# Attention, a mixing block and two feed-forward blocks on one core: three orders of work changed where the mixing loop hands over

## The chip, the cores and the metric

The kernel runs on one NeuronCore of a Trainium2 chip. The core has five engines, each with an instruction queue of its own that it works off strictly in order: TensorE (PE, matrix multiply), VectorE (DVE), ScalarE (ACT), GpSimd (POOL) and SyncE (SP, which here starts the transfers). They meet only through semaphores: an instruction waits until a counter has reached a value, and raises another when it is done. The metric is the time of one execution on the device in microseconds (us), the median of several.

## The reference

```python
def _attn_ref(q, k, v, centroids):            # per head: queries and keys of one cluster see each other
    ...
    mask = q_assign[:, :, :, None] == k_assign[:, :, None, :]
    scores = np.where(mask, scale * np.matmul(q, k.transpose(0, 1, 3, 2)), -1000000000.0)
    ...
    return np.matmul(attn, v)
def _moe_ref(x, U, V, w_ch1, w_ch2):
    xt = x.transpose(0, 2, 1)
    h = xt @ U @ V                            # mixing along the sequence, rank 32
    u = x + h.transpose(0, 2, 1)
    ch = np.maximum(u @ w_ch1, 0.0) @ w_ch2
    return u + ch
def _moe2_ref(x, w_in, conv_w, w_out):
    h = np.maximum(x @ w_in, 0.0)
    ...                                       # conv_out: three taps along the sequence
    return h * (1.0 / (1.0 + np.exp(-conv_out))) @ w_out
```

Batch 2, 8 heads, 768 tokens, head size 64, so a model width of 512; the hidden widths are 2048 and 1024. The three functions run one after the other.

## The kernel before

All large products are made with fp32 operands split in two parts, a rounded high part (`hi`, made by ScalarE) and the rest (`lo`, the value less its high part, made by VectorE or GpSimd), as three products: hi·hi, hi·lo, lo·hi. A tile that PE multiplies therefore passes through ScalarE first and through VectorE or GpSimd next.

**Attention** (up to about 270 us) runs over 16 heads. Its last period already starts the mixing: `mix_cross(0)`, `mix_cross(1)`, `sum_low(0)`, `sum_low(1)`.

**Mixing.** The result is worked off in `NX` = 8 blocks, four column blocks of 128 (`KT`) for each of two batches; `UP_AT` = 6. For block i PE makes `mix_cross(i)` (L1660): the transposed x and x·U in one product for six token tiles, into one of three PSUM slots (`i % 3`), in two halves of three tiles (`banks`). VectorE's `sum_low(i)` (L1106 to L1115) adds up the x·U columns and splits them into `low_parts`: a reduction, a cast, a subtraction. PE transposes these (`turn_low`, L1673), ScalarE copies the transpose out (`take_low`, L802, writes `low_T`), and PE adds V times it to the slot (`mix_back`, L1682). Then ScalarE copies the finished block out (L937, `X_row`, in the tiles `h_pad`, `probs` or `x`) and makes its rounded part `act_hi` (L942), and VectorE makes `act_lo` (L1339). PE's order is

```python
for i in range(NX - 1):
    mix_back(i)
    if i + 2 < NX:
        mix_cross(i + 2, banks=(0,))
    turn_low(i + 1)
    if i + 2 < NX:
        mix_cross(i + 2, banks=(1,))
    if i + 1 == UP_AT:
        up(0, 0, 0)
up(1, 1, 0, between=lambda: mix_back(NX - 1))
```

`turn_low(i)` waits for the split of `sum_low(i)`, `sum_low(i)` for both halves of `mix_cross(i)`. `act_lo` is wanted by the first `up`, which waits for `mix_lo` 4, that is, for four blocks.

**First feed-forward block.** 2048 hidden columns are 16 tiles of 128, taken in pairs q of two tiles for each of two batches. The first pair of a batch is *plain*: `up` (L1555) multiplies each tile outright into PSUM banks 6 and 7. For the other pairs the products are arranged as seven smaller ones (`multiply`, L1590) on sums of blocks: sums of weights (`sum_A` on VectorE, L1275 to L1282) and sums of activations, the *token sums* (`sum_T` on VectorE, L1295, four for each batch, k = 0 to 3, made in place, each needing the one before). ScalarE rounds the token sums (`high_T`, L794) and VectorE takes the rest (`low_T`, L1300); PE's product k = 2 wants three of the four. A plain tile's relu is in `tile(q, t)`: on ScalarE the relu of the PSUM banks into `hid_hi` (the name in rows is `q_A`, L859 and L864), on VectorE its low half into `hid_lo` (`k_A`, L1231 and L1239). `down_rows` (L1620) multiplies the hidden tiles by the second weights; ScalarE's `high_B(d)` and GpSimd's `low_B(d)` (L637, `k_B<-rawB,q_B`) split that weight tile, `high_A` (L770) and `low_A` (L627) those of `up` and `multiply`. `keep` (L869) copies a product out of PSUM so that the next may use the bank.

PE's order behind the mixing: `up(0)`, `mix_back(6)`, `turn_low(7)`, first half of `up(1)`, `mix_back(7)`, second half of `up(1)`, two `down_rows` of tile 0, then by turns `multiply(1, k)` and one `down_rows`. The first `multiply` waits for the low half of `tile(0, 1)` (`block_lo` 4), the fifth `down_rows`, the first of tile 1, for `low_B(1)`. GpSimd's order there: `low_B(0)`, six `low_A(1, k)`, `low_B(1)`.

The order on each queue is written out by hand, as the functions below show.

Of the kernel before, what the change touches and what calls it, by code (L numbers as in the profile page):

```python
# [38 lines left out]
def build(nc, q_T, k_T, v, centroids, U, V, w_ch1, w_ch2, w_in, conv_w, w_out, out):  # L39
# [5 lines left out]
    KT = DM // P  # L45
# [21 lines left out]
    with ctx:  # L67
# [12 lines left out]
        def bank(i, n=BANK):  # L80
            return psum[:, i * BANK:i * BANK + n]
# [46 lines left out]
        R3, NX = 3 * R, B * KT  # L128
        UP_AT = NX - 2
# [41 lines left out]
        def X_row(b, c):  # L171

            if b:
                return x_whole[:, c, :]
            return h_pad[c][:, 1:S + 1] if c < 2 else probs[c - 2]

        def X_block(b, i, j):
            if b:
                return x_whole[:, 2 * i:2 * i + 2, j * HALF:(j + 1) * HALF]
            return probs_pair[:, :, j * HALF:(j + 1) * HALF] if i else h_pair[:, :, 1 + j * HALF:1 + (j + 1) * HALF]  # L180

        def T_block(low, i, j):

            return flat((probs_T_lo if low else probs_T_hi)[i][:]).rearrange("p (c n) -> p c n", c=2)[
                :, :, j * HALF:(j + 1) * HALF]
# [115 lines left out]
        def mix_slot(i):  # L301

            at = (i % 3) * 2 * BANK
            return psum[:, at:at + 2 * BANK].rearrange("p (a n) -> p a n", a=2)[:, :, 0:3 * (P + R)].rearrange(
                "p a (t n) -> p a t n", t=3)
# [51 lines left out]
        def nth_product(q, k):  # L357

            return 7 * (q - plain_before(q)) + k
# [11 lines left out]
        def nth_up(e):  # L371

            return 2 * plain_before(NQ) + e - BASE if e >= BASE else 2 * plain_before(e // 2) + e % 2
# [303 lines left out]
        def _(act):  # L677
# [108 lines left out]
            def high_T(b, k):  # L786

                i, j = T_ORDER[k]
                act.wait_ge(T_summed, KT * b + k + 1)
                if b:  # L790
                    act.wait_ge(product, nth_product(PAIRS * b - 1, 7))
                else:
                    act.wait_ge(weighted, NTILE // 2)
                nc.scalar.copy(T_block(0, i, j), X_block(b, i, j)).then_inc(T_hi_done, 1)  # L794
# [56 lines left out]
            def halves(ap):  # L851
                return ap.rearrange("p (a n) -> p a n", a=2)

            def tile(q, t):

                if q == 0 and t == 0:
                    for i, half in enumerate(HALVES):
                        act.wait_ge((first_up_half, up_done)[i], 1)
                        nc.scalar.activation(hid_hi[0][:, half], hidden[:, i, :], ACT.Relu).then_inc(block_hi, 1)  # L859
                else:  # L860
                    act.wait_ge(up_done, nth_up(2 * q + t) + 1)
                    if q:
                        act.wait_ge(down_done, 2 * q - 2)
                    nc.scalar.activation(halves(hid_hi[q % 2 * 2 + t][:]), hidden, ACT.Relu).then_inc(block_hi, 2)  # L864
# [19 lines left out]
            def prepare(q, ks):  # L884

                for k in ks:
                    if q == NQ:
                        high_A2(k)
                    else:
                        high_A(q, k)  # L890
# [39 lines left out]
            for i in range(NX):  # L930
                b, c = i // KT, i % KT
# [14 lines left out]
                if i + 1 == NX - 1:  # L946
                    prepare(1, range(1))

            high_T(0, 0)
            high_T(0, 1)  # L950
            tile(0, 1)
            prepare(1, range(1, 3))
            high_T(0, 2)
            prepare(1, range(3, 6))
# [69 lines left out]
        def _(dve):  # L1024
# [76 lines left out]
            def sum_low(i):  # L1101

                dve.wait_ge(mix_crossed, i + 1)
                if i:
                    dve.wait_ge(low_split, i)
                nc.vector.tensor_reduce(low_sum[:], mix_slot(i)[:, :, :, P:P + R].rearrange("p a t r -> p r a t"),  # L1106
                                        AX.XY, ALU.add).then_inc(low_summed, 1)
                dve.wait_ge(low_summed, i + 1)
                if i:
                    dve.wait_ge(low_turned, i)  # L1110
                high = low_parts[:, 0:3:2, :]
                nc.vector.tensor_copy(high.bitcast(F32R), low_sum[:].unsqueeze(1).broadcast_to([P, 2, R])
                                      ).then_inc(low_high, 1)
                dve.wait_ge(low_high, i + 1)
                nc.vector.tensor_tensor(low_parts[:, 1, :], low_sum[:], low_parts[:, 0, :], ALU.subtract  # L1115
                                        ).then_inc(low_split, 1)
# [106 lines left out]
            def halves(ap):  # L1223
                return ap.rearrange("p (a n) -> p a n", a=2)

            def tile(q, t):

                if q == 0 and t == 0:
                    for i, half in enumerate(HALVES):
                        dve.wait_ge(block_hi, i + 1)  # L1230
                        nc.vector.scalar_tensor_tensor(hid_lo[0][:, half], hidden[:, i, :], 0.0,  # L1231
                                                       hid_hi[0][:, half].bitcast(F32), ALU.max, ALU.subtract
                                                       ).then_inc(block_lo, 1)
                        if i == 0:
                            sum_T(0, range(1))
                else:
                    dve.wait_ge(block_hi, 4 * q + 2 * t + 2)
                    at = q % 2 * 2 + t
                    nc.vector.scalar_tensor_tensor(halves(hid_lo[at][:]), hidden, 0.0,  # L1239
                                                   halves(hid_hi[at][:].bitcast(F32)), ALU.max,  # L1240
                                                   ALU.subtract).then_inc(block_lo, 2)
# [43 lines left out]
            def sum_T(b, ks=range(4)):  # L1285

                X = lambda i, j: X_block(b, i, j)
                for k, (dst, one, other) in enumerate(((X(0, 0), X(0, 1), X(0, 0)), (X(0, 1), X(1, 1), X(0, 1)),
                                                       (X(1, 1), X(1, 1), X(0, 0)), (X(1, 0), X(1, 0), X(1, 1)))):
                    if k not in ks:  # L1290
                        continue
                    dve.wait_ge(x_joined, KT * b + (KT if k else 2))
                    if k:
                        dve.wait_ge(T_summed, KT * b + k)
                    nc.vector.tensor_tensor(dst, one, other, ALU.subtract).then_inc(T_summed, 1)  # L1295

            def low_T(b, k):
                i, j = T_ORDER[k]
                dve.wait_ge(T_hi_done, KT * b + k + 1)
                nc.vector.tensor_tensor(T_block(1, i, j), X_block(b, i, j), T_block(0, i, j).bitcast(F32),  # L1300
                                        ALU.subtract).then_inc(T_lo_done, 1)
# [32 lines left out]
                                            ).then_inc(gated_lo, 1)  # L1334

            for i in range(NX):
                dve.wait_ge(mix_hi, i + 1)
                b, c = i // KT, i % KT
                nc.vector.tensor_tensor(act_lo[:, b, c, :], X_row(b, c), act_hi[:, b, c, :].bitcast(F32),  # L1339
                                        ALU.subtract).then_inc(mix_lo, 1)  # L1340
                if i + 2 < NX:
                    sum_low(i + 2)
                if i + 1 == UP_AT:
                    sum_A(1)
                    tile(0, 0)
                if i + 1 > UP_AT:
                    sum_T(0, range(i - UP_AT + 1, i - UP_AT + 2))

            def total_up(b, at):
                dve.wait_ge(down_done, at)  # L1350
# [9 lines left out]
            def take_out(b):  # L1360
                if b:
                    dve.wait_ge(stored, 16 * NT * b)
                for i in range(1, NT, 2):
                    dve.wait_ge(*((out_ready, (NT - 1) * b + i + 1) if i < NT - 1
                                  else (down_done, BASE + FF2 * (b + 1))))
                    nc.vector.tensor_copy(out_sb[:, i, :], bank(i)).then_inc(out_dve, 1)

            low_T(0, 0)
            tile(0, 1)
            low_T(0, 1)  # L1370
            low_T(0, 2)
            sum_T(0, range(3, 4))
# [465 lines left out]
```

## Time and profile before

| | |
|---|---|
| median of 3 runs | 686.34 us (686.31 to 687.02) |
| profiled execution, its own time | 685.39 us |
| its span in the profile | 683.5 us |
| PE busy (matrix multiply) | 667.9 us, 98% |
| PE weight load | 619.5 us, 91% |
| DVE busy | 458.9 us, 67% |
| ACT busy | 415.5 us, 61% |
| POOL busy | 263.6 us, 39% |
| chain that ended last | PE 92%, DVE 5%, issue 2%, ACT 1% |
| PE's granted clock, mean | 0.999 of full speed |

Busy time is the sum of an engine's instruction lengths, overlaps counted once, over the whole span; it says nothing on where the rest lies. Instructions of one engine overlap a little (the next starts before the last has written its end), so the step from one start to the next is shorter than an instruction's length. In rows of the timeline the bracket tells how long the engine stood idle before an instruction and whose instruction ended that. The chain that ended last is followed back from the end, at each step to what released it; "issue" is time for which it has no cause.

### The profile page before, as it was taken

How to read it: one execution, taken by the hardware profiler on the slowest of the kernel's cores; microseconds unless marked ns; L12 is line 12 of the kernel's file. 1: busy time of each engine (PE TensorE's matmuls, PEld its weight loads, DVE VectorE, ACT ScalarE, POOL GpSimd, SP SyncE). 2: the span in 40 equal slices, each digit the busy share in tenths (PEclk: the TensorE clock that was granted, in tenths of full speed). 3: DMA queues.
4: the chain of work that ended last, by engine and by line, in shares of the span. 5: the costliest groups of instructions: out<-in, count | busy, mean ns of one | idle time of the engine just before them, and what ended most of it. 6: DMA issues, size and time to landing. Idle time of an engine off the chain costs nothing.

```text
span 683.5 us, 13067 instructions
## 1 busy us (share of the span) xinstructions
PE 667.9 (98%) x4330; PEld 619.5 (91%) x4330; DVE 458.9 (67%) x878; ACT 415.5 (61%) x875; POOL 263.6 (39%) x284
## 2 busy tenths in 40 slices
PE   8999999999999999879999999999999999999997
PEld 8899999999999998779999899999999999999996
DVE  6988888888888886585444634534553378867665
ACT  6887877788878786574444334355443346656554
POOL 5654554444455201066455444677754200000000
PEclk9999999999999999999999999999999999999999
DMA  6664455555543330003211221211221112221422
GB/s 158 166 156 119 122 126 129 140 136 137 129 115 93 87 99 32 1 17 107 63 62 64 77 62 62 62 62 63 61 86 54 47 63 62 63 63 62 124 78 93
DMA packets 36239, 59.86 MB, mean 88 GB/s; under 512 B 7968, under 2 KB 14336, under 8 KB 36192
## 3 DMA queue, kind: packets, MB, share of 16 engines
q1 hardware_dynamic: 35968, 59.03, 31.2%
q8 instruction: 27, 0.44, 0.3%
q10 hardware_dynamic: 224, 0.23, 0.1%
q14 instruction: 20, 0.16, 0.1%
HBM read 36.72 MB, written 4.62 MB: 60 GB/s over the span
## 4 chain that ended last, share of the span: by engine, by line
PE 92%; DVE 5%; issue 2%; ACT 1%; POOL 0%; DVEq 0%; ACTq 0%
PE psum L1620 18%; PE psum L1590 14%; PE psum L1555 12%; PE psum L1517 10%; PE psum L1499 10%; PE psum L1487 10%; PE psum L1638 10%; PE psum L1464 3%; PE psum L1526 3%; PE psum L1446 1%; PE psum L1660 1%; ACT act_hi L942 1%; DVE x L1295 1%; DVE probs_T_lo L1300 1%; DVE neg_max L1087 0%
## 5 line engine op out<-in xcount | busy, mean ns | idle before, releaser
L1087 DVE TENSOR_REDUCE neg_max<-psum 128x1 f32<-128x768 f32 x96 | 91.6, 955 | 32.3 <-PE psum L1487 31.6
L1098 DVE TENSOR_TENSOR probs_T_lo<-psum,probs_T_hi 128x384 fp32r<-128x384 f32 x192 | 101.3, 546 | 2.6 <-ACT probs_T_hi L714 2.4
L704 ACT ACTIVATE probs<-psum,neg_max 128x768 f32<-128x768 f32 x96 | 87.8, 914 | 1.2 <-DVE neg_max L1087 1.2
L1499 PE MATMUL psum<-identity,probs 128*128 128x128 f32 x576 | 83.0, 277 | 0.8 <-DVE probs_T_lo L1098 0.7
L714 ACT CAST probs_T_hi<-psum 128x384 fp32r<-128x384 f32 x96 | 45.9, 479 | 48.9 <-PE psum L1499 48.6
L1517 PE MATMUL psum<-probs_T_hi,v_parts 128*128 128x256 f32 x288 | 74.6, 296 | 0.5 <-DVE x L1134 0.5
L637 POOL TENSOR_TENSOR k_B<-rawB,q_B 128x512 fp32r<-128x512 f32 x32 | 41.4, 1294 | 85.4 <-ACT q_B L784 85.3
L1517 PE MATMUL psum<-probs_T_lo,v_parts 128*128 128x256 f32 x288 | 70.5, 281 | 0.0
L1499 PEld LDWEIGHTS psum<-identity,probs 128*128 128x128 f32 x576 | 63.6, 141 | 7.1 <-DVE probs_T_lo L1098 2.6
L1487 PE MATMUL psum<-k_A,q_A 128*128 128x512 f32 x192 | 68.7, 360 | 0.5 <-ACT probs L704 0.5
L1487 PE MATMUL psum<-k_B,q_B 80*128 80x512 f32 x192 | 60.8, 340 | 0.2 <-DVE k_B L1200 0.2
L1517 PEld LDWEIGHTS psum<-probs_T_hi,v_parts 128*128 128x128 f32 x288 | 54.5, 189 | 0.6 <-DVE x L1134 0.6
L1517 PEld LDWEIGHTS psum<-probs_T_lo,v_parts 128*128 128x128 f32 x288 | 54.7, 190 | 0.0
L1555 PE MATMUL psum<-act_hi,wA_hi 128*128 128x384 f32 x160 | 53.7, 336 | 0.0
L1555 PE MATMUL psum<-act_hi,wA_lo 128*128 128x384 f32 x160 | 53.6, 335 | 0.0
L1555 PE MATMUL psum<-act_lo,wA_hi 128*128 128x384 f32 x160 | 53.5, 334 | 0.0
L716 ACT CAST probs_T_hi<-psum 128x384 fp32r<-128x384 f32 x96 | 46.6, 486 | 0.0
L1620 PE MATMUL psum<-q_A,q_B 128*128 128x512 f32 (+1 forms) x128 | 43.3, 339 | 0.6 <-POOL k_B L637 0.6
L1620 PE MATMUL psum<-qk_lo,q_B 128*128 128x512 f32 (+1 forms) x128 | 43.3, 338 | 0.0
L1620 PE MATMUL psum<-k_A,q_B 128*128 128x512 f32 (+1 forms) x128 | 43.3, 338 | 0.0
L1620 PE MATMUL psum<-qk_hi,q_B 128*128 128x512 f32 (+1 forms) x128 | 43.2, 337 | 0.0
L1620 PE MATMUL psum<-q_A,k_B 128*128 128x512 f32 (+1 forms) x128 | 43.1, 337 | 0.0
(214 smaller groups left out, 1843.2 us busy)
## 6 DMA issues: line engine op xcount, KB each, us to landing
rawB<-in_moe_w_ch SPq DMA_DIRECT2D x32, 256.0 KB, 2.6
k_A<-qk_hi SPq DMA_DIRECT2D x30, 192.0 KB, 4.3
rawA<-in_moe_w_ch SPq DMA_DIRECT2D x16, 256.0 KB, 3.0
qk_raw<-in_moe_w_ch SPq DMA_DIRECT2D x16, 256.0 KB, 3.4
rawA<-in_moe_w_in SPq DMA_DIRECT2D x16, 256.0 KB, 3.1
rawB<-in_moe_w_out SPq DMA_DIRECT2D x16, 256.0 KB, 2.7
qk_raw<-in_q SPq DMA_DIRECT2D x16, 192.0 KB, 3.3
v_raw<-in_v SPq DMA_DIRECT2D x16, 192.0 KB, 2.4
```

The source lines that it names most:

```text
L704: nc.scalar.activation(probs[s][:], psum[:, s * 2 * BANK:s * 2 * BANK + S], ACT.Exp, bias=neg_max[:, i % 4:i % 4 + 1], scale=1.0, accum_ou ...
L714: nc.scalar.copy(dst[:, 0:HT, :], bank(4, HT * P).rearrange("p (t n) -> p t n", t=HT)).then_inc(hi_a, 1)
L716: nc.scalar.copy(dst[:, HT:NT, :], bank(5, HT * P).rearrange("p (t n) -> p t n", t=HT)).then_inc(hi_b, 1)
L1087: nc.vector.tensor_reduce(neg_max[:, i % 4:i % 4 + 1], psum[:, s:s + S], AX.X, ALU.max, negate=True).then_inc(maxed, 1)
L1098: nc.vector.tensor_tensor(lo[:, t0:t1, cols], bank(b, (t1 - t0) * P).rearrange("p (t n) -> p t n", n=P), hi[:, t0:t1, cols].bitcast(F32), ...
L1487: last = nc.tensor.matmul(psum[:, s + lo:s + hi], q[par][:, t * P:(t + 1) * P], k[par][:, lo:hi], start=(part == 0), stop=(part == 1), ski ...
L1499: last = nc.tensor.transpose(psum[:, at:at + P], probs[i % 2][:, t * P:(t + 1) * P], identity[:])
L1517: last = nc.tensor.matmul(bank(6, PAIR), v_parts[par][:, t, :, :].rearrange("p a d -> p (a d)"), part[slot][:, t, :], start=(t == 0 and i ...
L1555: last = nc.tensor.matmul(o, w[par][:, c, :], a[:, b, c, cols], start=(c == 0 and i == 0), stop=(c == KT - 1 and i == 2))
L1590: last = nc.tensor.matmul(bank(at, HALF), A_blocks(wl, first)[:, c, :], operand(al)[:, c, :], start=(begins and c == 0 and i == 0), stop=( ...
L1620: last = nc.tensor.matmul(psum[:, lo:hi], w[par][:, j * P:(j + 1) * P], a[:, lo - j * S:hi - j * S], start=(first and i == 0 and lo % BANK ...
L1638: last = nc.tensor.matmul(bank(t), a[par][:, t * P:(t + 1) * P], w[par][:], start=(first and i == 0), stop=(i == 2), skip_group_check=True)
```

## The change

Three things are put in another order; no instruction is added, removed or altered.
- On VectorE, in the mixing loop, `sum_low(i + 2)` comes ahead of the wait for `act_hi` and of `act_lo(i)`, instead of behind it.
- On VectorE, token sum 1 comes right behind `tile(0, 0)`, ahead of `act_lo(6)`, and token sum 2 behind `act_lo(6)`, ahead of `act_lo(7)`; before, they stood behind `act_lo(6)` and `act_lo(7)`.
- On both, `tile(0, 1)` moves to the front: on ScalarE ahead of `high_T(0, 0)` and `high_T(0, 1)`, on VectorE ahead of `low_T(0, 0)`.

```diff
--- before.py
+++ after.py
@@ -946,9 +946,9 @@
                 if i + 1 == NX - 1:
                     prepare(1, range(1))
 
+            tile(0, 1)
             high_T(0, 0)
             high_T(0, 1)
-            tile(0, 1)
             prepare(1, range(1, 3))
             high_T(0, 2)
             prepare(1, range(3, 6))
@@ -1334,17 +1334,19 @@
                                             ).then_inc(gated_lo, 1)
 
             for i in range(NX):
+                if i + 2 < NX:
+                    sum_low(i + 2)
+                b, c = i // KT, i % KT
                 dve.wait_ge(mix_hi, i + 1)
-                b, c = i // KT, i % KT
                 nc.vector.tensor_tensor(act_lo[:, b, c, :], X_row(b, c), act_hi[:, b, c, :].bitcast(F32),
                                         ALU.subtract).then_inc(mix_lo, 1)
-                if i + 2 < NX:
-                    sum_low(i + 2)
                 if i + 1 == UP_AT:
                     sum_A(1)
                     tile(0, 0)
-                if i + 1 > UP_AT:
-                    sum_T(0, range(i - UP_AT + 1, i - UP_AT + 2))
+                if i + 1 == UP_AT:
+                    sum_T(0, range(1, 2))
+                if i == UP_AT:
+                    sum_T(0, range(2, 3))
 
             def total_up(b, at):
                 dve.wait_ge(down_done, at)
@@ -1365,8 +1367,8 @@
                                   else (down_done, BASE + FF2 * (b + 1))))
                     nc.vector.tensor_copy(out_sb[:, i, :], bank(i)).then_inc(out_dve, 1)
 
+            tile(0, 1)
             low_T(0, 0)
-            tile(0, 1)
             low_T(0, 1)
             low_T(0, 2)
             sum_T(0, range(3, 4))
```

## Rows read from the trace of the kernel before

**Rows 1.** Stretches: from and to, busy us (instructions) of each engine, PE's granted clock, DMA
```profile
269.90:286.30 16.40, 12.31 (x84) 11.10 (x83) 8.07 (x20) 9.67 (x18) 0.00 (x0) 1.00 0.08 31
...
307.10:380.00 72.90, 72.90 (x416) 68.07 (x417) 33.06 (x54) 31.65 (x72) 39.56 (x39) 1.00 0.22 73
```

**Rows 2.** Timeline of PE in the mixing loop: start, length, [idle before, releaser]
```profile
269.11 0.98 PE L1660 MATMUL psum<-U_turn,x 128*128 128x160 f32 x6
269.93 0.27 PE L1673 MATMUL psum<-identity,low_parts 128*96 128x128 f32 x1
270.03 0.98 PE L1660 MATMUL psum<-U_turn,x 128*128 128x160 f32 x6
270.74 0.62 PE L1682 MATMUL psum<-V_parts,low_T 96*128 96x384 f32 x2
271.20 0.98 PE L1660 MATMUL psum<-U_turn,x 128*128 128x160 f32 x6
273.00 0.31 PE L1673 MATMUL psum<-identity,low_parts 128*96 128x128 f32 x1 [0.82 <-DVE low_parts L1115]
...
285.46 0.31 PE L1673 MATMUL psum<-identity,low_parts 128*96 128x128 f32 x1 [0.82 <-DVE low_parts L1115]
...
286.32 0.44 PE L1555 MATMUL psum<-act_hi,wA_hi 128*128 128x384 f32 x1
```

**Rows 3.** Timeline of DVE in the mixing loop
```profile
274.38 0.96 DVE L1339 TENSOR_TENSOR act_lo<-h_pad,act_hi 128x768 fp32r<-128x768 f32 x1 [1.43 <-ACT act_hi L942]
275.25 0.35 DVE L1106 TENSOR_REDUCE low_sum<-psum 128x32 f32<-128x192 f32 x1
...
275.87 0.19 DVE L1115 TENSOR_TENSOR low_parts<-low_sum,low_parts 128x32 f32<-128x32 f32 x1
```

**Rows 4.** Timeline of ACT in the mixing loop
```profile
273.51 0.83 ACT L942 CAST act_hi<-h_pad 128x768 fp32r<-128x768 f32 x1
```

**Rows 5.** Tile `low_sum`, by instruction: shortest, middle and longest in ns
```profile
L1112 DVE CAST low_parts<-low_sum x8: 195/195/616, 263.7 to 288.1; 128x64 fp32r<-128x64 f32 x8
```

**Rows 6.** Timeline of PE behind the loop
```profile
295.46 0.34 PE L1555 MATMUL psum<-act_hi,wA_lo 128*128 128x384 f32 x1
...
299.98 0.41 PE L1590 MATMUL psum<-act_hi,wA_hi 128*128 128x384 f32 x1 [2.08 <-DVE k_A L1239]
...
307.08 0.50 PE L1620 MATMUL psum<-q_A,q_B 128*128 128x512 f32 x1 [0.56 <-POOL k_B L637]
```

**Rows 7.** Timeline of DVE behind the loop
```profile
291.33 0.56 DVE L1231 SCALAR_TENSOR_TENSOR k_A<-psum,q_A 128x384 fp32r<-128x384 f32 x1
293.43 0.96 DVE L1339 TENSOR_TENSOR act_lo<-x,act_hi 128x768 fp32r<-128x768 f32 x1 [1.54 <-ACT act_hi L942]
294.31 2.06 DVE L1295 TENSOR_TENSOR h_pad<-probs,h_pad 128x768 f32<-128x768 f32 x1
...
300.99 1.50 DVE L1300 TENSOR_TENSOR probs_T_lo<-probs,probs_T_hi 128x768 fp32r<-128x768 f32 x1
302.40 1.50 DVE L1295 TENSOR_TENSOR probs<-probs 128x768 f32<-128x768 f32 x1
```

**Rows 8.** Timeline of ACT behind the loop
```profile
297.14 0.81 ACT L864 ACTIVATE q_A<-psum 128x768 fp32r<-128x768 f32 x1
297.84 0.70 ACT L770 CAST v_parts<-qk_raw 128x256 fp32r<-128x256 f32 x2
...
303.93 0.83 ACT L794 CAST probs_T_hi<-probs 128x768 fp32r<-128x768 f32 x1 [3.74 <-DVE probs L1295]
```

**Rows 9.** Timeline of POOL behind the loop
```profile
291.88 1.30 POOL L637 TENSOR_TENSOR k_B<-rawB,q_B 128x512 fp32r<-128x512 f32 x1 [23.35 <-ACT q_B L784]
294.00 1.55 POOL L627 TENSOR_TENSOR wA_lo<-qk_raw,wA_hi 128x512 fp32r<-128x512 f32 x1 [0.81 <-ACT wA_hi L770]
298.31 1.94 POOL L627 TENSOR_TENSOR v_parts<-qk_raw,v_parts 128x256 fp32r<-128x256 f32 x2 [2.77 <-ACT v_parts L770]
300.20 1.46 POOL L627 TENSOR_TENSOR wA_lo<-v_raw,wA_hi 128x256 fp32r<-128x256 f32 x1
```

## The prediction

> **What bounds the kernel now.** I read the page first: the matrix engine PE is busy nearly throughout, so a gain must come from a place where it stands still. Then the table of stretches. From 307.1 us to 380 PE is busy for all of 72.90 us, while in the mixing stage, 269.9 to 286.3, it works 12.31 of 16.40 us and POOL does nothing [rows 1]. Anything that brings PE's work after 307.1 forward by x shortens the kernel by x, since what follows there is PE's own order of work. The edit touches the mixing loop and the hand-over behind it, up to the first `down_rows` of hidden tile 1, which PE starts at 307.08 after waiting for POOL's `low_B(1)`. I call that instruction the anchor.
>
> Third, the timelines of the loop, engine by engine. Block after block PE does the same: transpose (`turn_low`), half a cross product, `mix_back`, half a cross product, and then it stands for 0.82 us until VectorE (DVE) has made `low_parts` [rows 2]. The transposes of blocks 1 and 6 start at 269.93 and 285.46, so five periods take 15.53 us, 3.11 us each. What DVE waits for is in its own rows: `act_lo(1)` starts at 274.38 after 1.43 us of waiting for ScalarE's `act_hi`, and `sum_low(3)` follows at 275.25 [rows 3], although its input was long complete. ScalarE in turn writes `act_hi(1)`, 273.51 to 274.34, only after copying out the transpose [rows 4]. So the present period is a closed ring: transpose, low copy, `act_hi`, `act_lo`, `sum_low`, next transpose.
>
> **The change, part one: `sum_low(i+2)` ahead of `act_lo(i)`.** Nothing is added or removed; each `sum_low` remains three instructions. Its waits are now only the end of the cross product and DVE's own earlier work. Taking T as the start of a transpose, the rows give two new limits for the period.
> PE's own order, without the stall: transpose to second cross half 0.10 (269.93 to 270.03), to `mix_back` 0.71 (to 270.74), to the next first half 0.46 (to 271.20), to the next transpose 0.82 (as 269.11 to 269.93): 2.09 us [rows 2].
> The ring through DVE: the cross half starts at T+0.10 and takes 0.98, so it ends at T+1.08; about 0.04 to start DVE (an estimate from the step of 0.04 between `act_hi`'s end at 274.34 and the `act_lo` that it releases at 274.38); `sum_low` takes 275.25 to 276.06, 0.81; about 0.06 back to PE (276.06 to the transpose at 276.12 that follows by the same period). That is T+1.99. PE's 2.09 is the longer, by a margin of 0.10.
> ScalarE fits in: its copy of a block starts at `mix_back`'s end, T+0.81+0.62+0.04, T+1.47, while `act_hi` ends at about T+1.34 (273.00 to 274.34). DVE's `act_lo` takes 0.87 between starts (274.38 to 275.25) behind a `sum_low` that ends at T+1.93, so it is over at T+2.89, before the next `sum_low` can start at T+2.09+1.12. The new wait at the head of DVE, for the cross product, holds back only `act_lo`; the first user of that is `up(0)`, which wants block 3 and finds it two periods old.
> First transpose of the five at 269.93 as now, the last at 269.93 + 5 x 2.09 = 280.38 instead of 285.46: 5.08 us. `up(0)` follows 0.81 behind instead of 0.86 (286.32 before), so it starts at 281.19: **5.13 us earlier**. It can't be more, as this is PE's own pace. The lower bound uses the longest cast in a `sum_low`: of eight, one took 0.616, the middle ones 0.195 [rows 5]; 0.42 more in each ring makes 2.41, and five periods gain 3.5. I take 5.13, from the usual length.
>
> **Part two: the plain tile's relu and the token sums.** From here t counts from `up(0)`'s first matmul, 286.32 before. ScalarE now does `tile(0,1)`'s relu before `high_T(0,0)` and `(0,1)`, DVE its low half before `low_T(0,0)`, and the token sums 1 and 2 (`sum_T`) go ahead of `act_lo(6)` and `act_lo(7)`. All are the same instructions.
> PE's wait before the first product is 2.08 us, until t 13.66, and is for that low half [rows 6]. It will shrink. But it isn't the anchor: at 307.08, t 20.76, PE waits again, for POOL [rows 6]. By the code POOL's `low_B(1)` needs ScalarE's `high_B(1)`, which stands behind `high_T(0,3)` and `keep(1,0)`, and `high_T(0,3)` waits 3.74 us for DVE's last token sum [rows 8]. That sum ends at 303.90 (302.40 + 1.50) [rows 7], t 17.58, and 3.18 us later the anchor starts. So I ask when the last sum ends.
> The same DVE and POOL instructions block each other: the first sum of 294.31 lasts 2.06 because POOL's instruction of 294.00 ends at 295.55 and 0.82 follows; the `low_T` of 300.99 ends 0.83 after the POOL instruction of 300.20 does (301.66); the last sum has the same length [rows 7, 9]. POOL's is stretched as well: 1.55 instead of about 1.25, the `act_lo` of 293.43 being ahead of it. So they take turns; DVE holds 0.83 and POOL about 1.25 for 512 columns (1.30 at 291.88, nothing ahead of it). For 256 columns I take 0.69: the piece of 300.20, 1.46 long, less a DVE turn of 0.83, would be 0.63; the two pieces of 298.31 took 1.94 with one such turn partly ahead. The Trainium skill, "SBUF — State Buffer", "Who interferes with whom", states that a VectorE instruction with two SBUF inputs and a GpSimd instruction that reads SBUF exclude each other for the whole instruction; the trace agrees (2.06 is 1.24 of standing and 0.82). By that rule the tail's gain is eaten up, as in the walk below; without it part two would be worth another 1.6.
> The walk, t: DVE ends the low half of `tile(0,0)` as now (start 291.33, 5.01) and at 5.48 starts sum 1, no longer idle until 7.11 (293.43). POOL's `low_B(0)` is ready at 5.56 (291.88), so it stands until 6.3 and ends at 7.6. `act_lo(6)`, ready at 7.11, ends at 8.4. `low_A(1,0)`, at 7.68 now (294.00), comes next, to 9.7; then sum 2, to 10.5; `act_lo(7)`, to 11.3 (its `act_hi` stands ahead of the relu on ScalarE, so it is done by 9.5); low half of `tile(0,1)`, which reads PSUM and takes no turn, to 12.2. So the first product starts near 12.3, PE's wait falling to about 0.7 (it is free at 299.98 - 2.08, t 11.6). ScalarE: the relu starts when `up(1)` ends, 295.46 + 0.34, t 9.52, takes 0.70 to the next start (297.14 to 297.84), then come two roundings of 0.83 that overlap by 0.11 as the relu does (0.72 each), then the first weight rounding, 0.4 (an estimate from 0.70 for two): 12.1, against 11.99 (298.31) for POOL now [rows 8, 9]. `low_T`'s and POOL pieces alternate from 12.14: `low_T(0,0)` 12.97, POOL 13.66, `low_T(0,1)` 14.49, POOL 15.18, `low_T(0,2)` 16.01, POOL 16.70, last sum 17.53. If POOL wins the first turn, the sum ends at 18.23.
> So the last sum ends at 17.5 to 18.2 instead of 17.58: the 1.6 us of earlier start (5.48 against 7.11) go to POOL instructions that used to run while DVE stood idle. With the 3.18 behind it, and perhaps a turn of `low_T(0,3)` against `low_B(1)`, the anchor comes at 20.7 to 21.4. I take 20.95, 0.2 later than now relative to `up(0)`. Bounds: 1.6 gained, 0.7 lost.
>
> **Sum.** -5.13 + 0.2 = -4.9 us. The profiled execution took 685.39 (span 683.5 and 1.89 around it), so 680.5; the median shown, 686.34, lies 0.95 higher, so **681.4** there.
>
> **Rivals.**
> *The tail gains as well.* For it: PE's 2.08 us wait surely falls, and a turn or two of DVE and POOL may miss each other. Against: the ring of turns above. With the whole 1.6: 686.34 - 5.13 - 1.6 = 679.6.
> *DVE paces the loop.* PE leads by only 0.10 us per period; a `sum_low` slower by 0.42 beside PE's matmuls gives 686.34 - 3.5 + 0.2 = 683.0. Against: in the loop's own rows the reduction, the cast and the subtraction together take 0.81.
> *The change doesn't do what it says:* another wait, such as that for the low copy, holds the transpose at the old period. Then only the tail is left, 1.6 gained to 0.7 lost: 684.7 to 687.0. No row names such a wait; after 269.11 the loop shows one turn of PE without a stall.
> *Slower:* the relu at ScalarE's head. It waits for `up(1)`, and behind it now stand two roundings, the weights, `keep(1,0)` and `high_B(1)`; each us by which `up(1)` ends later than t 9.5 reaches the anchor. It decides once that takes back 4.9 us, with `up(1)` ending after t 14.4. At 16.4 the time would be 688.3. For it: `up(1)` itself waits for DVE's half tiles. Against: those stand ahead of everything moved here.
>
> **How the numbers follow.** Chances: forecast 0.57, tail gains 0.18, DVE paces 0.17, no effect 0.05, slower 0.03. The time is the forecast's, 681.4. The range reaches to the two rivals beside it, 679.6 to 683.0. I call 0.2%, 1.4 us, what a measurement can tell, so faster means below 684.97: 0.92; same 0.05; slower 0.03.
>
> **What would show it.** Right: five transpose periods of 2.1 us without a stall named DVE; `up(0)` near 281.2; PE's wait before the first product under 1 us; the anchor near 302.1; POOL's `low_B(0)` near 2 us long. Wrong: a stall of PE on `low_parts` left in the loop; sums of under 1 us each and an anchor before 301; or PE standing somewhere behind 307, where I count no change.

## The result

The changed kernel takes 682.05 us (median of 4, 681.33 to 683.13) against 686.5 us of the kernel before (median of 4): 4.45 us less, a ratio of 0.9936 with a 95% interval of 0.9921 to 0.9952. Forecast were 4.9 us less, 681.4 us, with 679.6 to 683.0 as the range. The profiled execution has a span of 680.3 us instead of 683.5.

The lines of stages, of the changed kernel (from and to, then busy us and instructions of each engine, PE's granted clock, the DMA share and GB/s): the mixing loop and the stretch after the anchor.

```profile
269.90:281.20 11.30, 11.30 (x84) 11.29 (x83) 7.67 (x21) 9.72 (x16) 0.00 (x0) 1.00 0.15 48
...
302.00:375.00 73.00, 72.75 (x407) 67.87 (x408) 32.59 (x54) 31.89 (x72) 39.92 (x40) 0.98 0.24 73
```

Against [rows 1] PE now works for all of 11.30 us of the loop. New is the 0.98 in the clock of the second line, where the kernel before had 1.00.

PE in the loop, changed kernel:

```profile
270.47 0.27 PE L1675 MATMUL psum<-identity,low_parts 128*96 128x128 f32 x1
...
280.94 0.27 PE L1675 MATMUL psum<-identity,low_parts 128*96 128x128 f32 x1
...
281.75 0.44 PE L1557 MATMUL psum<-act_hi,wA_hi 128*128 128x384 f32 x1
```

The transposes follow at 2.09 to 2.10 us (270.47 to 280.94, five periods) without the stall of [rows 2], and `up(0)` starts 11.28 us after the first, instead of 16.39. DVE's side of it:

```profile
273.69 0.36 DVE L1106 TENSOR_REDUCE low_sum<-psum 128x32 f32<-128x192 f32 x1 [0.41 <-PE psum L1662]
...
274.42 0.95 DVE L1341 TENSOR_TENSOR act_lo<-h_pad,act_hi 128x768 fp32r<-128x768 f32 x1
```

What `sum_low` waits for is now PE's cross product, 0.41 us, and `act_lo` follows it without any wait, where [rows 3] had 1.43.

Behind the loop, PE, DVE and POOL of the changed kernel:

```profile
294.01 0.41 PE L1592 MATMUL psum<-act_hi,wA_hi 128*128 128x384 f32 x1 [0.71 <-DVE k_A L1239]
...
300.31 0.41 PE L1592 MATMUL psum<-probs_T_hi,v_parts 128*128 128x384 f32 x1 [1.80 <-POOL v_parts L627]
...
302.25 0.66 PE L1622 MATMUL psum<-q_A,q_B 128*128 128x512 f32 x1 [0.66 <-POOL k_B L637]
```

```profile
287.23 0.95 DVE L1295 TENSOR_TENSOR h_pad<-probs,h_pad 128x768 f32<-128x768 f32 x1
...
290.08 2.05 DVE L1295 TENSOR_TENSOR probs<-probs,h_pad 128x768 f32<-128x768 f32 x1
...
293.79 2.35 DVE L1300 TENSOR_TENSOR probs_T_lo<-h_pad,probs_T_hi 128x768 fp32r<-128x768 f32 x2
...
297.48 1.48 DVE L1295 TENSOR_TENSOR probs<-probs 128x768 f32<-128x768 f32 x1
```

```profile
287.31 2.03 POOL L637 TENSOR_TENSOR k_B<-rawB,q_B 128x512 fp32r<-128x512 f32 x1 [18.23 <-ACT q_B L784]
...
293.95 2.79 POOL L627 TENSOR_TENSOR v_parts<-qk_raw,v_parts 128x256 fp32r<-128x256 f32 x2 [2.64 <-ACT v_parts L770]
```

For comparison, PE's wait before product k = 2 in the kernel before:

```profile
305.24 0.41 PE L1590 MATMUL psum<-probs_T_hi,v_parts 128*128 128x384 f32 x1 [0.83 <-POOL v_parts L627]
```

PE's wait before the first product fell from 2.08 to 0.71 us [rows 6], but before product k = 2 it grew from 0.83 to 1.80, and before the anchor it is 0.66 (0.56 before). Token sum 1 now takes 0.95 us and POOL's `low_B(0)` 2.03, the reverse of [rows 7, 9], and sum 2 takes 2.05. The last sum ends at 298.96, 17.21 us after `up(0)` (17.58 before), and the anchor starts 20.50 us after `up(0)` (20.76 before). Its first matmul is 0.66 us long, against 0.50 in [rows 6]. Stretches of one us each around it:

```profile
302.00:303.00 1.00, 0.76 (x2) 0.66 (x3) 0.97 (x2) 0.44 (x2) 1.00 (x2) 0.72 0.00 0
303.00:304.00 1.00, 1.00 (x5) 0.81 (x5) 1.00 (x2) 0.03 (x1) 0.61 (x1) 0.50 0.49 152
...
305.00:306.00 1.00, 1.00 (x6) 1.00 (x5) 0.03 (x1) 0.00 (x0) 0.62 (x1) 0.58 0.75 246
306.00:307.00 1.00, 1.00 (x7) 0.91 (x7) 0.00 (x0) 0.41 (x1) 0.25 (x1) 1.00 0.05 18
```

The granted clock goes from full (2.4 GHz) to half (1.2 GHz) within the us from 302, and is back up by 306.

The next point compared is the start of VectorE's token sums of the second batch, in the kernel before and in the changed one:

```profile
385.34 6.07 DVE L1295 TENSOR_TENSOR x<-x 128x768 f32<-128x768 f32 x4
```

```profile
382.06 6.07 DVE L1295 TENSOR_TENSOR x<-x 128x768 f32<-128x768 f32 x4
```

The 3.2 us by which the span is shorter come out as follows, each a difference of starts in the two traces: 5.11 from the first transpose to `up(0)`, 0.26 from there to the anchor; less 1.55 from the anchor to the first token sum of the second batch (302.25 to 382.06, 79.81 us, against 307.08 to 385.34, 78.26), less 0.08 behind that, and less 0.54 that attention took longer this time (first transpose at 270.47 instead of 269.93).

### The profile page after: what moved, and what is told of

It is laid out like the page before. It is cut to its first block, busy times and chain, and to the rows that moved or that the text cites. A ratio compares the mean times of both kernels' runs of the same rounds, so it can differ in the third digit from the quotient of the medians.

```text
span 680.3 us, 13067 instructions
## 1 busy us (share of the span) xinstructions
PE 668.6 (98%) x4330; PEld 620.9 (91%) x4330; DVE 460.3 (68%) x878; ACT 415.6 (61%) x875; POOL 263.5 (39%) x284
## 4 chain that ended last, share of the span: by engine, by line
PE 93%; DVE 4%; issue 1%; ACT 1%; POOL 0%; DVEq 0%; ACTq 0%
PE psum L1622 19%; PE psum L1592 14%; PE psum L1557 12%; PE psum L1519 10%; PE psum L1489 10%; PE psum L1501 10%; PE psum L1640 10%; PE psum L1466 3%; PE psum L1528 3%; PE psum L1662 2%; PE psum L1448 1%; DVE x L1295 1%; DVE probs L1295 1%; DVE neg_max L1087 0%; DVE probs_T_lo L1300 0%
```

## The experiments

Attention's length differs from execution to execution: the first transpose came between 269.93 and 273.87 us in the profiles, and the five latest (from 272.55 us on) are the five profiles with half clock somewhere between 10 and 22 us. So each profile is read from its own first transpose or `up(0)`. Medians and ratios go against runs of the kernel before on the same chip in the same session.

### One part at a time

Four kernels, each with one part of the change or all but one.

```diff
 e1: only this                               e2: all but this
+    if i + 2 < NX: sum_low(i + 2)
     dve.wait_ge(mix_hi, i + 1)
     ... act_lo(i)
-    if i + 2 < NX: sum_low(i + 2)
 e3: the change, with token sums 1 and 2 back behind act_lo(6) and act_lo(7)
 e4: the change, with this back on ScalarE (and tile(0, 1) behind low_T(0, 0) on VectorE)
-    tile(0, 1)
     high_T(0, 0)
     high_T(0, 1)
+    tile(0, 1)
```

> Only sum_low goes ahead of act_lo; relu and token sums stay where they were. In the changed kernel the loop gave 5.11 us (first transpose to up(0): 11.28 us instead of 16.39), the stage behind it 0.26, and PE then ran at about half clock from 302.7 to 305.6, which cost some 1.5 us. Theory A, the clock loss comes from the moved relu and sums (they regroup PE's waits just ahead of the anchor): here the clock stays at 1.0 there and the whole 5.1 us show, 681.4 us. Rival B, the clock loss comes from the denser loop: the same stretch at half clock, gain 3.6, 682.9 us.

> Only the relu and the token sums are moved; the loop is as before. Theory A: anchor 0.26 us earlier, then the half-clock stretch costs 1.5, so 1.2 slower than before, 687.7 us. Rival B (clock loss from the denser loop): 0.3 faster, 686.2 us, clock 1.0 throughout. PE's wait before the first product about 0.7 us in both.

> The changed kernel with the token sums back behind act_lo(6) and act_lo(7); the relu stays moved. The last token sum then ends as late after up(0) as before (17.6 us), so the anchor is 20.8 us after up(0). The first product can start one VectorE instruction (0.87 us) earlier than before, 12.8 us after up(0). Without a half-clock stretch 681.4 us, with it 682.9. If the half-clock stretch needs a long wait of PE between the two groups of products, as the changed kernel has (1.80 us), it should come here too: the first product comes early and the anchor late.

> The changed kernel with the relu back behind the two roundings on ScalarE and behind low_T(0,0) on VectorE; the token sums stay moved. The first product comes later than in the changed kernel (about 13.1 us after up(0) instead of 12.26), so PE's waits are split more evenly, some 1.6 and 0.9 us. The last token sum ends at 17 to 17.6. Without a half-clock stretch 681.2 us, with it 682.7.

PE's waits behind the loop, one block each for e1, e2, e3 and e4 in this order; in each the rows are the first product, product k = 2 and the anchor:

```profile
298.79 0.41 PE L1590 MATMUL psum<-act_hi,wA_hi 128*128 128x384 f32 x1 [2.10 <-DVE k_A L1239]
...
304.04 0.41 PE L1590 MATMUL psum<-probs_T_hi,v_parts 128*128 128x384 f32 x1 [0.78 <-POOL v_parts L627]
...
305.88 0.50 PE L1620 MATMUL psum<-q_A,q_B 128*128 128x512 f32 x1 [0.55 <-POOL k_B L637]
```

```profile
299.18 0.41 PE L1592 MATMUL psum<-act_hi,wA_hi 128*128 128x384 f32 x1 [0.68 <-DVE k_A L1239]
...
305.49 0.41 PE L1592 MATMUL psum<-probs_T_hi,v_parts 128*128 128x384 f32 x1 [1.88 <-POOL v_parts L627]
...
307.42 0.50 PE L1622 MATMUL psum<-q_A,q_B 128*128 128x512 f32 x1 [0.65 <-POOL k_B L637]
```

```profile
294.83 0.41 PE L1590 MATMUL psum<-act_hi,wA_hi 128*128 128x384 f32 x1 [1.23 <-DVE k_A L1239]
...
301.38 0.41 PE L1590 MATMUL psum<-probs_T_hi,v_parts 128*128 128x384 f32 x1 [2.12 <-POOL v_parts L627]
...
303.21 0.80 PE L1620 MATMUL psum<-q_A,q_B 128*128 128x512 f32 x1 [0.53 <-POOL k_B L637]
```

```profile
298.28 0.41 PE L1592 MATMUL psum<-act_hi,wA_hi 128*128 128x384 f32 x1 [1.58 <-DVE k_A L1239]
...
303.51 0.41 PE L1592 MATMUL psum<-probs_T_hi,v_parts 128*128 128x384 f32 x1 [0.81 <-POOL v_parts L627]
...
305.35 0.50 PE L1622 MATMUL psum<-q_A,q_B 128*128 128x512 f32 x1 [0.55 <-POOL k_B L637]
```

| | first transpose to `up(0)` | `up(0)` to end of last sum | `up(0)` to anchor | anchor to end of span | ratio to before (95%) |
|---|---|---|---|---|---|
| before | 16.39 | 17.58 | 20.76 | 376.42 | |
| change | 11.28 | 17.21 | 20.50 | 378.05 | 0.9936 (0.9921 to 0.9952) |
| e1, loop only | 11.28 | 17.55 | 20.73 | 376.42 | 0.9929 (0.9907 to 0.9951) |
| e2, all but the loop | 16.39 | 17.23 | 20.51 | 376.48 | 1.0011 (0.9992 to 1.0030) |
| e3, loop and relu | 11.28 | 17.98 | 21.16 | 377.79 | 0.9945 (0.9925 to 0.9966) |
| e4, loop and sums | 11.28 | 17.03 | 20.20 | 376.45 | 0.9904 (0.9883 to 0.9925) |

The loop alone gives the whole gain; the rest alone gives none that can be measured (its interval holds 1). The parts behind the loop work against each other: the moved sums bring the last sum forward by 0.5 us (e4 against e1), the moved relu puts it back by 0.2 to 0.4 (the change against e4, e3 against e1). In exchange the relu brings the first product forward, but PE then only meets a longer wait before k = 2. As whole times the change, e1, e3 and e4 can't be told apart, for their intervals overlap (those of e3 and e4 only just touch).

On the clock theory A had it half right. In the profiles the clock fell around the anchor in the change and in e3, both with loop and relu, where PE stands 1.80 and 2.12 us before product k = 2, and not in e1 or e4, where it stands 0.78 and 0.81. So the denser loop by itself did not bring it there, which speaks against B; it is one profile of each. But in e2's profile, with nearly the same three waits as in the change, it stayed up, which A did not expect. Over its 12 executions e2 went both ways: five with a mean clock of 0.998 or more took 684.89 to 686.80 us, seven with 0.992 to 0.997 took 688.03 to 690.32. The mean alone doesn't tell where an execution lost it: e1's and e4's profiles show half clock between 10 and 18 us, and none at the anchor. What decides between the two is not settled by these runs.

### Work in PE's wait

```diff
                 for k in range(7):
+                    if q == 1 and k == 2:
+                        for _ in range(24):
+                            last = nc.tensor.matmul(psum[:, 8 * BANK - P:8 * BANK], nothing[:], nothing[:],
+                                                    start=True, stop=True)
+                        last.then_inc(filled, 1)      # join(1, 0), which reads that bank, waits for it
                     multiply(q, k)
```

> The changed kernel with 24 matmuls of zeros (128x128, unused columns of PSUM bank 7, some 0.056 us each) ahead of PE's product k = 2, inside its wait of 1.80 us; 1.3 us of it become work, nothing that counts is made later. Theory A, the half-clock stretch behind the anchor follows from that wait of PE: it goes, and anchor to end is 376.4 us as in the kernel before instead of 378.05. Rival B, it comes from the transfers or from work behind the anchor: it stays, 378. The anchor itself stays at 31.8 us after the first transpose in both.

Stretches of one us around its anchor, and PE's waits before product k = 2 and the anchor:

```profile
302.00:303.00 1.00, 0.44 (x2) 0.40 (x3) 0.96 (x2) 0.76 (x2) 1.00 (x2) 1.00 0.00 0
303.00:304.00 1.00, 1.00 (x8) 0.92 (x7) 1.00 (x1) 0.00 (x0) 0.93 (x1) 1.00 0.12 37
```

```profile
300.62 0.41 PE L1595 MATMUL psum<-probs_T_hi,v_parts 128*128 128x384 f32 x1 [0.51 <-POOL v_parts L628]
...
302.56 0.49 PE L1625 MATMUL psum<-q_A,q_B 128*128 128x512 f32 x1 [0.65 <-POOL k_B L638]
```

The wait shrinks from 1.80 to 0.51 us and the clock stays at 1.00; from the anchor to the first sum of the second batch it is 78.25 us, as in the kernel before, instead of 79.81. In all, five of e5's six executions have a mean clock of 0.999 or 1.000, against one of ten of the unaltered change, the other nine at 0.997 (the ten are the four above and the six of e8 below, which ran on the same chip as e5). So in the changed kernel the half clock hangs on PE's standing still ahead of the anchor; e2 says that such waits do not bring it every time. The expectation for the end was missed: 377.44 instead of 376.4, since the last stage took 117.71 us from 562.29 on, against 116.5 from the same instruction on in e8, with PE waiting 0.62 and 0.28 us for VectorE near 646 and 655. In that stage ScalarE waited up to 4.3 us for the transfer of a weight tile. Whether the added matmuls have a part in that was not tried. The median, 681.93 us (0.9942, 0.9922 to 0.9961), is no better than that of the change.

> The changed kernel once more, unaltered, beside these three on one chip: the first transpose to the anchor 31.8 us, anchor to end 378 us with the half-clock stretch, 376.4 in an execution without it.

Measured: 681.4 us (0.9933, 0.9916 to 0.9949); anchor at 20.50 us after `up(0)`, 377.48 from there to the end, again with half clock around the anchor. Of six executions one had a mean clock of 1.000 and took 680.76 us, five had 0.997 and took 681.22 to 683.28.

### The chain to the anchor

```diff
     prepare(1, range(3, 6))              # ScalarE; e7: the same with tile(0, 1) as in e4
+    keep(1, 0)
+    high_B(1)
     high_T(0, 3)
...
-    prepare(1, range(6))                 # GpSimd
+    prepare(1, range(3))
+    low_B(1)
+    prepare(1, range(3, 6))
```

> The changed kernel with keep(1,0) and high_B(1) ahead of high_T(0,3) on ScalarE, which waits there 3.16 us for the last token sum, and low_B(1) behind the third of GpSimd's six low_A. If the anchor was held by this chain behind the last token sum, PE's waits of 1.80 and 0.66 us go, the anchor comes about 29.3 us after the first transpose instead of 31.8, and with no wait there the clock stays up: anchor to end 376.4. About 4 us faster than the changed kernel. If the pieces of GpSimd that are now later (products k = 3 to 5 need them) or the last rounding hold PE instead, PE waits there and the gain shrinks to 1 or 2 us.

> The run before it with the relu back behind two roundings, as in the run with the sums moved and not the relu. PE then waits about 1.6 us before the first product instead of 0.7. If the moved relu helps once the anchor is free, this is 0.9 us slower than e6; if its only effect is to shift PE's wait, the same.

PE's waits behind the loop, and DVE, in e6:

```profile
294.20 0.41 PE L1598 MATMUL psum<-act_hi,wA_hi 128*128 128x384 f32 x1 [0.71 <-DVE k_A L1245]
...
302.40 0.41 PE L1598 MATMUL psum<-probs_T_hi,v_parts 128*128 128x384 f32 x1 [1.69 <-issue]
```

```profile
297.68 2.04 DVE L1301 TENSOR_TENSOR probs<-probs 128x768 f32<-128x768 f32 x1
300.63 1.20 DVE L1306 TENSOR_TENSOR probs_T_lo<-probs,probs_T_hi 128x768 fp32r<-128x768 f32 x1 [0.90 <-ACT probs_T_hi L797]
301.75 0.55 DVE L1253 TENSOR_TENSOR conv_all<-psum,gate 128x384 f32<-128x384 f32 x1
```

The waits before k = 2 and the anchor are gone: the anchor comes 28.85 us after the first transpose, against 31.78. So it was held by the chain behind the last sum. That holds for product k = 2 too: the row of the changed kernel names a GpSimd instruction there, but by the code this product wants `keep(1,0)`, which ended 0.11 us before it (300.20) and stood on ScalarE behind the rounding of the last sum. PE now stands for 1.69 us before product k = 3, which needs `join(1,0)`; that ends at 302.30, in the queue behind the last `low_T`. The median is 680.53 us (0.9920, 0.9902 to 0.9937), 0.9 below the change beside it; from the first transpose to the end it is 407.14 us against 409.26, so 2.1 less. Both are short of the 4 us expected.

PE, DVE and POOL in e7:

```profile
295.64 0.41 PE L1598 MATMUL psum<-act_hi,wA_hi 128*128 128x384 f32 x1 [1.58 <-DVE k_A L1245]
```

```profile
297.51 0.95 DVE L1301 TENSOR_TENSOR probs<-probs 128x768 f32<-128x768 f32 x1
```

```profile
298.05 1.57 POOL L637 TENSOR_TENSOR k_B<-rawB,q_B 128x512 fp32r<-128x512 f32 x1 [2.14 <-ACT q_B L787]
```

e7 was expected to be slower than e6 or the same and is the fastest kernel of the study: 678.14 us, 0.9881 (0.9865 to 0.9897), 3.3 us below the change beside it. With the relu back, PE waits 1.58 us before the first product and nowhere else up to 304. `keep(1,0)` comes later, so `low_B(1)` too (at 298.05, POOL having waited 2.14 us), and the last `low_T` and the last sum run meanwhile, the sum in 0.95 us; in e6 it took 2.04.

```diff
     sum_T(0, range(3, 4))                # VectorE, on top of e6
+    join(1, 0)
     low_T(0, 3)
+    for i in range(UP_AT, NX):           # e10 only: act_lo(6), act_lo(7), taken out of the loop
+        low_act(i)
```

> The changed kernel with keep(1,0), high_B(1) and low_B(1) early, as before, and VectorE's join(1,0) ahead of low_T(0,3), where VectorE waits 0.90 us for a rounding. In the run without this PE waited 1.69 us before product k = 3; join ended only at 302.30, behind low_T(0,3). If that order was the cause, join ends near 300.3 and PE's wait is under 0.3 us; first transpose to end 405.5 us instead of 407.1, some 676.5 us. If GpSimd's pieces hold product k = 3 as well, the wait stays at a us or more.

> The run before it with act_lo(6) and act_lo(7), which only the second batch reads, put behind low_T(0,3), so that VectorE has two instructions less (1.74 us, and their turns with GpSimd) between up(0) and the first product. If VectorE's load is what is left of PE's waits, the 0.71 us before the first product goes as well and the first transpose to end takes 404.7 us, about 675.7 us. If ScalarE's roundings (the relu ends 10.3 us after up(0), high_T(0,2) at 13.2) hold VectorE instead, the wait stays near 0.4.

A later wait of PE in e9, then in e10, and VectorE and ScalarE ahead of it in e9:

```profile
307.66 0.41 PE L1600 MATMUL psum<-probs_T_hi,wA_hi 128*128 128x384 f32 x1 [0.70 <-issue]
```

```profile
308.48 0.42 PE L1601 MATMUL psum<-probs_T_hi,wA_hi 128*128 128x384 f32 x1 [1.93 <-issue]
```

```profile
304.50 1.43 DVE L1281 TENSOR_TENSOR qk_raw<-rawA 128x256 f32<-128x256 f32 x1 [0.70 <-POOL v_parts L627]
```

```profile
306.47 0.71 ACT L773 CAST v_parts<-qk_raw 128x256 fp32r<-128x256 f32 x2 [2.59 <-issue]
307.09 0.47 ACT L872 COPY conv_all<-psum 128x384 f32<-128x384 f32 x1
```

In both the expected wait goes (1.69 before k = 3; in e10 the 0.71 before the first product as well), and PE stands later instead, 0.70 and 1.93 us, before product k = 5. The profile names no cause there, but code and rows together point to one. By the code that product wants ScalarE's third `keep` (L872), which ends 0.10 us before PE goes on, at 307.56 in e9 and 308.38 in e10. It stands behind two roundings of sums of weights for pair 2, for which ScalarE waited 2.59 and 5.29 us; VectorE makes these sums (`sum_A(2)`) and had itself waited 0.70 us in both for GpSimd's last `low_A` of pair 1. No run moves this chain, so it is read and not tried. From the first transpose to the end e9 takes 406.55 us (405.5 expected), e10 408.65 (404.7 expected; it has half clock from 309 to 312, behind its wait), e6 407.14 and e7 406.07. The medians are 679.47 (0.9904, 0.9889 to 0.9918) and 679.74 us (0.9916, 0.9901 to 0.9931): neither beats e7.

### GpSimd's turns taken away

Both kernels here leave out most of GpSimd's subtractions for pair 1, each of which then covers 2 of 128 columns of a block. There is one execution of each.

```diff
+    cols = slice(0, 2 if q == 1 else P)
-    pool.tensor_tensor(A_blocks(1, first, n), src, A_blocks(0, first, n).bitcast(F32),
+    pool.tensor_tensor(A_blocks(1, first, n)[:, :, cols], src[:, :, cols],
+                       A_blocks(0, first, n)[:, :, cols].bitcast(F32),
                        ALU.subtract).then_inc(wA_lo_done, 1)
```

> The changed kernel with GpSimd's six low_A of pair 1 done on 2 of 128 columns of each block only (the rest of these low weight parts is left out, so part of pair 1's product is left out). GpSimd then takes almost no turns with VectorE between 288 and 302 us but for low_B(0). Theory A, the turns with GpSimd ate the earlier start of the token sums: the last sum ends about 14.9 us after up(0) instead of 17.2, and the anchor follows some 2 us earlier. Rival B, VectorE there waits for ScalarE's roundings anyway: the last sum ends at 16.5 or later.

> The kernel before with the same thing left out. From its rows without the turns the last sum would end about 15.2 us after up(0) instead of 17.6. If the turns alone ate the gain of the moved sums, this kernel and the one beside it differ by the 1.6 us of earlier start; if the order of ScalarE's roundings limits both, by 0.4 or less.

VectorE in e11 (the change, `up(0)` at 282.91) with sum 2 and the last sum, ScalarE's rounding of sum 2 in e11, then sum 1 and the last sum in e12 (the kernel before, `up(0)` at 290.15):

```profile
290.00 1.30 DVE L1343 TENSOR_TENSOR act_lo<-x,act_hi 128x768 fp32r<-128x768 f32 x1 [0.68 <-ACT act_hi L944]
291.23 0.95 DVE L1297 TENSOR_TENSOR probs<-probs,h_pad 128x768 f32<-128x768 f32 x1
...
293.39 0.96 DVE L1241 SCALAR_TENSOR_TENSOR k_A<-psum,q_A 128x768 fp32r<-128x768 f32 x1 [0.34 <-ACT q_A L866]
...
296.13 0.97 DVE L1302 TENSOR_TENSOR probs_T_lo<-probs,probs_T_hi 128x768 fp32r<-128x768 f32 x1
297.03 0.95 DVE L1297 TENSOR_TENSOR probs<-probs 128x768 f32<-128x768 f32 x1
```

```profile
295.26 0.84 ACT L796 CAST probs_T_hi<-probs 128x768 fp32r<-128x768 f32 x1
```

```profile
298.14 0.96 DVE L1297 TENSOR_TENSOR h_pad<-probs,h_pad 128x768 f32<-128x768 f32 x1
...
304.57 0.95 DVE L1297 TENSOR_TENSOR probs<-probs 128x768 f32<-128x768 f32 x1
```

Every sum that took 1.5 to 2.06 us takes 0.95 or 0.96, so the stretching is POOL's doing. The last sum ends 15.07 us after `up(0)` in e11 and 15.37 in e12: the turns cost 2.1 us in the changed kernel and 2.2 in the one before. Theory A holds for the cost, but not for the difference: without turns the moved parts gain 0.30 us, with them 0.37, where e12's expectation gave 1.6 if the turns alone ate the gain, and 0.4 or less if ScalarE's roundings limit both. The turns did not eat the 1.6 us of earlier start. One turn is left in e11, that of `act_lo(6)` (1.30 us) with `low_B(0)`; without it VectorE would only have waited longer for the relu, for which it stands 0.34 us next. The whole executions took 679.43 and 687.01 us, with 687.09 for the kernel before beside them; e12's profile has half clock between 12 and 16 us.

## Why the prediction was right, and where it was not

- **The loop: right in mechanism and size.** Forecast 5.13 us and a period of 2.09; measured 5.11 and 2.09. The ring over `act_hi` and `act_lo` was the period, and PE's own order takes its place. e1 shows that this part is the whole gain. "DVE paces the loop" did not come: `sum_low` had 0.41 us to spare before its input.
- **The walk behind the loop: close in its times, wrong in the reason given.** Forecast: last sum at 17.5 to 18.2 us after `up(0)`, first product at 12.3 with a wait of 0.7, `low_B(0)` near 2 us; measured 17.21, 12.26 with 0.71, and 2.03. VectorE and POOL alternated in the order of the walk, but POOL's turn for 256 columns took 0.60 us (from 296.14, the end of the first two `low_T`, to 296.74, the end of POOL's first two pieces) and not 0.69, the first `low_T` began 0.1 earlier, and POOL did not win the first turn. So the anchor, forecast 0.2 later, came 0.26 earlier, although the way from the last sum to it was 3.29 us and not 3.18. The step that failed is "the 1.6 us of earlier start ... go to POOL instructions": e11 and e12 show a gain of no more than 0.30 us without the turns. There VectorE stands behind ScalarE (0.68 us for `act_hi(6)`, 0.34 for the relu in e11), and `low_T(0,2)` starts right behind its rounding (296.13 behind 296.10), which ends 13.19 us after `up(0)` and, with the relu behind two roundings in e12, at 12.68. So the 1.6 us of the rival "the tail gains as well" were out of reach for this change, as far as e11 shows; e4, without that relu, has the anchor 0.56 earlier than the kernel before.
- **What the prediction did not have: the clock.** "What follows there is PE's own order of work" was taken to mean that the anchor's gain arrives whole. In the profile 1.55 of 5.37 us went to a half clock around and behind the anchor. The prediction looked at PE's waits before the first product and before the anchor, not at the one between them, before k = 2, and not at what a longer one could do to the clock.
- **The total: in part luck.** The walk erred to the other side by 0.46 us. The stages of the two profiles give 3.7 us (5.37 less 1.55 and 0.08); the other 0.7 of the medians' 4.45 is not found in them, since the profiled execution of the kernel before, 685.39, lay 1.1 us under its median and that of the change at its own. The forecast of 4.9 lies inside the interval of the ratio (5.4 to 3.3 us), which is too wide to tell the clock's share.
- **Rivals.** "The change doesn't do what it says" fell with e1; "slower", by the relu at ScalarE's head, fell in its size: `up(1)` was not late, but the moved relu does put the anchor back, by 0.3 to 0.4 us (the change against e4, e3 against e1).

## What to carry to other kernels

In a chain of queues that wait for each other, look for an instruction whose input is long complete and which stands behind one that waits for another engine: putting it ahead cost nothing here, and the new period could be read off the rows as the longer of the busiest engine's own order and the shortened ring. When a wait of the bottleneck engine is shortened, find the next wait on it before counting the gain: here an earlier first product only made the wait for the second group longer, and leaving that move out was better in e7 against e6 (678.14 and 680.53 us). A move that only shifts a wait can still cost: the lengthened wait of the change was followed by half clock, and that went when the wait was filled.

## What the hardware showed

PE's granted clock fell to half for about 3 us behind a wait of 1.80 us that ended 6.3 us after one of 0.71, and cost 1.55 us; with 24 matmuls of zeros within that wait it stayed up. Nearly the same waits (0.68, 1.88 and 0.65 us) left it at full in e2's profile, so a profile of one execution does not settle whether a kernel has this loss; the mean clock of all its executions says more, though not where the loss lies.

A VectorE instruction of 768 columns with two inputs in SBUF took 0.95 us alone and 2.05 beside a GpSimd instruction that had started first, and GpSimd's 1.30 became 2.03 when VectorE was first (287.23 and 287.31 in the changed kernel). The Trainium skill, "SBUF — State Buffer", "Who interferes with whom", states that the ports which the two engines share are an exclusive lock, that a VectorE instruction with two SBUF inputs contends with a GpSimd instruction that reads SBUF, and that the order of issue decides which of them blocks. These rows agree: GpSimd ends 1.29 us after 288.05, which is 0.82 into the token sum, and 0.82 is what sum 2 takes behind the GpSimd instruction that ends at 291.31.
